# Gate logits with token columns moving, turned back once a batch, in a fused attention and expert kernel

## What was changed

The gate product is turned round. The stationary side is now the gate weight of a pair, 128 x 32 (16 columns of weights and 16 of zeros), and the tokens move: 128 at a time into four groups of 32 partitions, then the remaining 256 in four pieces of 64. The products of a pair lie in the bank as logits by token column, and VectorE copies or adds them into `logitsT` (128 x 192 instead of 128 x 96). Once for each batch, TensorE turns `logitsT` back with one transpose and two products against parts of the identity, and VectorE copies the result to `logits`; for the first batch beside step 18, for the second in the tail. The last pair keeps the old form and is added to the turned-back logits. `mean_parts` gets two buffers, and the copy into it waits for the transfer of two pairs ago instead of the last. Fourteen turns of the identity, whose result is not used, are added in the tail in three places. The clearing of `logits` is gone, and a clearing of the 16 extra weight columns is added on GpSimd.

```diff
-            gate_w = sb("gate_w", [P, KD, 2 * E], where=room)
+            gate_w = sb("gate_w", [P, KD, 32], where=room)
...
-            mean_parts = sb("mean_parts", [P, THIRD, 2, D], where=room)
+            mean_parts = sb("mean_parts", [P, 2, THIRD, 2, D], where=room)
...
-                    if n >= 2:
-                        dve.wait_ge(means_loaded[(n - 1) % VBUF], 16 * MEAN_LOADS * ((n + 1) // VBUF))
-                    nc.vector.tensor_copy(mean_parts[:].rearrange("p u h d -> p h u d"), mean_bank).then_inc(means_copied, 1)
+                    if n >= 3:
+                        dve.wait_ge(means_loaded[(n - 2) % VBUF], 16 * MEAN_LOADS * (n // VBUF))
+                    nc.vector.tensor_copy(mean_parts[:, n % 2].rearrange("p u h d -> p h u d"), mean_bank).then_inc(means_copied, 1)
...
             def add_logits(m, share):
-                dve.wait_ge(logits_added, m + 1)
-                b = m // (H // 2)
-                to = logits[:, b * TPB:(b + 1) * TPB, :].rearrange("p t e -> p (t e)")
-                nc.vector.tensor_tensor(to, to, share, ALU.add).then_inc(logits_added, 1)
+                if m >= 1:
+                    dve.wait_ge(logits_added, m)
+                if m % (H // 2) == 0:
+                    nc.vector.tensor_copy(logitsT[:], share).then_inc(logits_added, 1)
+                else:
+                    nc.vector.tensor_tensor(logitsT[:], logitsT[:], share, ALU.add).then_inc(logits_added, 1)
+
+            def logits_out(b, bank):
+                dve.wait_ge(logits_turned, b + 1)
+                nc.vector.tensor_copy(logits[:, b * TPB:(b + 1) * TPB, :], bank.rearrange("p (t e) -> p t e", t=TPB)[:, :, 0:2 * E]).then_inc(logits_copied, 1)
...
-            def gate_multiply(m, bank, first=0, end=TPB):
+            def gate_multiply(m, bank):
...
-                pe.wait_ge(gate_xT_ready, m + 1 + (first > 0))
-                for j in range(first, end):
-                    last = nc.tensor.matmul(bank[:, j * 2 * E:(j + 1) * 2 * E], xT_gate[:, j * P:(j + 1) * P], gate_w[:, m % (H // 2), :], start=True, stop=True)
+                pe.wait_ge(gate_xT_ready, m + 1)
+                w = gate_w[:, m % (H // 2), :]
+                for part in range(4):
+                    rows = slice(part * 32, (part + 1) * 32)
+                    nc.tensor.matmul(bank[rows, 0:P], w, xT_gate[:, part * P:(part + 1) * P], start=True, stop=True)
+                for part in range(4):
+                    rows, first = slice(part * 32, (part + 1) * 32), 4 * P + part * QB
+                    last = nc.tensor.matmul(bank[rows, P:P + QB], w, xT_gate[:, first:first + QB], start=True, stop=True)
+                last.then_inc(gate_multiplied, 1)
...
+            def turn_logits(b, bank):
+                pe.wait_ge(logits_added, H // 2 if b == 0 else PAIRS - 1)
+                nc.tensor.transpose(bank[:, 0:P], logitsT[:, 0:P], ident[:])
+                for half in range(2):
+                    pick = ident[:].rearrange("p (t h e) -> p t h e", t=2, h=2)[:, :, half, :]
+                    last = nc.tensor.matmul(bank[half * QB:(half + 1) * QB, P:P + 64].rearrange("p (t e) -> p t e", t=2), logitsT[:, P:P + QB], pick, start=True, stop=True)
+                last.then_inc(logits_turned, 1)
...
             weigh(STEPS - 2)
+            keep_warm(6, p45[:, 0:P])
             weigh(STEPS - 1)
             gate_turn(PAIRS - 1, 0, 4)
             pe.wait_ge(max_ready, STEPS)
-            gate_multiply(PAIRS - 1, last_gate_bank, 0, 4)
+            turn_logits(1, last_turned_bank)
+            keep_warm(4, p45[:, 0:P])
+            last_gate_multiply(0, 4)
             gate_turn(PAIRS - 1, 4, TPB)
-            gate_multiply(PAIRS - 1, last_gate_bank, 4, TPB)
-            pe.wait_ge(logits_added, PAIRS + 1)
+            keep_warm(4, p45[:, 0:P])
+            last_gate_multiply(4, TPB)
+            pe.wait_ge(logits_added, PAIRS)
```

More of the change, by code:

```diff
@@ L62 @@
 GM = TPB * 2 * E
+GT_COLS = TPB * 32
+LOGITS_AT = 18
 STAGES = 4
@@ L113, in build @@
             mean_rows = sb("mean_rows", [KC, VBUF, 2, D], where=room)
-            sb("to_last_pieces", [P, 5 * CW - 2 * S - 2 * THIRD * D - 64 - 32 - VBUF * 2 * D], where=room)
+            sb("to_last_pieces", [P, 5 * CW - 2 * S - 4 * THIRD * D - 64 - 32 - VBUF * 2 * D], where=room)
             x_out = sb("x_out", [P, 2, GROUPS, GU // 2, 4 * D], where=room)
@@ L133, in build @@
             recip = sb("recip", [P, 2, GU], where=room)
+            logitsT = sb("logitsT", [P, GT_COLS], where=room)
             probsT = sb("probsT", [KC, 2, GU * P], where=room)
@@ L201, in build @@
         gate_turned = sem("gate_turned"); gate_xT_ready = sem("gate_xT_ready")
-        gate_multiplied = sem("gate_multiplied"); logits_added = sem("logits_added")
+        gate_multiplied = sem("gate_multiplied"); logits_added = sem("logits_added"); logits_turned = sem("logits_turned"); logits_copied = sem("logits_copied")
         neg_abs_done = sem("neg_abs_done"); exp_done = sem("exp_done"); exp1_done = sem("exp1_done"); ln_done = sem("ln_done")
@@ L238, in build @@
         o_bank = [p67[:, 512 * i:512 * i + GU * VC].rearrange("x (u c) -> x u c", u=GU) for i in range(2)]
-        gate_bank = [p67[:, 512 * i + GU * VC:512 * i + GU * VC + GM] for i in range(2)]
+        gate_bank = [p67[:, BANK * i + GU * VC:BANK * i + GU * VC + GT_COLS] for i in range(2)]
+        last_turned_bank = p23[:, BANK:BANK + GT_COLS]
         last_gate_bank = p23[:, 0:GM]
@@ L466, in _ @@
             link(pool.memset(half_sums[:], 0.0))
+            link(pool.memset(gate_w[:, :, 2 * E:32], 0.0))
             for i in range(2):
@@ L676, in means_out @@
                 for u in range(THIRD):
-                    of = bass.AP(mean_parts, u * 2 * D, [[16 * row, 8], [1, 2 * D]])
+                    of = bass.AP(mean_parts, (n % 2 * THIRD + u) * 2 * D, [[16 * row, 8], [1, 2 * D]])
                     to = bass.AP(mean_rows, (WK + 8 * u) * put + n % VBUF * 2 * D, [[put, 8], [1, 2 * D]])
@@ L881, in normalise @@
                     dve.wait_ge(gate_multiplied, m + 1)
+                if c == LOGITS_AT:
+                    dve.wait_ge(logits_turned, 1)
                 nc.vector.tensor_scalar_add(totals[:, b], o_bank[b][:, :, D], EPS).then_inc(eps_added, 1)
@@ L884, in normalise @@
                     add_logits(m, gate_bank[b])
+                if c == LOGITS_AT:
+                    logits_out(0, gate_bank[b])
                 if c >= 2:
@@ L913, in _ @@
             nc.vector.memset(p01[:, AT + S:AT + S + WINDOW], 0.0).then_inc(zeros_done, 1)
-            nc.vector.memset(logits[:], 0.0).then_inc(logits_added, 1)
             q_part(0)
@@ L933, in _ @@
                 normalise(c)
+            logits_out(1, last_turned_bank)
+            dve.wait_ge(logits_copied, 2)
             dve.wait_ge(gate_multiplied, PAIRS)
-            add_logits(PAIRS - 1, last_gate_bank)
+            last_logits = logits[:, TPB:NT, :].rearrange("p t e -> p (t e)")
+            nc.vector.tensor_tensor(last_logits, last_logits, last_gate_bank, ALU.add).then_inc(logits_added, 1)
             row = lambda i: r_sc[:, i, :]
@@ L943, in _ @@
             dve.wait_ge(consts_done, 6)
-            dve.wait_ge(logits_added, PAIRS + 1)
+            dve.wait_ge(logits_added, PAIRS)
             link(nc.vector.tensor_copy(te(0), logits[:, :, E:2 * E]))
@@ L1233, in weigh @@
                     gate_multiply(m, gate_bank[b])
+                if c == LOGITS_AT:
+                    turn_logits(0, gate_bank[b])
             def first_means():
@@ L1252, in gate_turn, with last_gate_multiply, keep_warm @@
                 last.then_inc(gate_turned, 1)
-            def gate_multiply(m, bank, first=0, end=TPB):
+            def gate_multiply(m, bank):
                 if m == 0:
                     pe.wait_ge(small_loaded, 32)
-                pe.wait_ge(gate_xT_ready, m + 1 + (first > 0))
+                pe.wait_ge(gate_xT_ready, m + 1)
[7 more added lines that the diff above has]
+                last.then_inc(gate_multiplied, 1)
+            def last_gate_multiply(first, end):
+                pe.wait_ge(gate_xT_ready, PAIRS + (first > 0))
                 for j in range(first, end):
-                    last = nc.tensor.matmul(bank[:, j * 2 * E:(j + 1) * 2 * E], xT_gate[:, j * P:(j + 1) * P], gate_w[:, m % (H // 2), :], start=True, stop=True)
+                    last = nc.tensor.matmul(last_gate_bank[:, j * 2 * E:(j + 1) * 2 * E], xT_gate[:, j * P:(j + 1) * P], gate_w[:, (PAIRS - 1) % (H // 2), 0:2 * E], start=True, stop=True)
                 if end == TPB:
                     last.then_inc(gate_multiplied, 1)
+            def turn_logits(b, bank):
[5 more added lines that the diff above has]
+                last.then_inc(logits_turned, 1)
             pe.wait_ge(consts_done, 1)
-            def keep_warm(count):
+            def keep_warm(count, bank=warm_bank):
                 for i in range(count):
-                    nc.tensor.transpose(warm_bank, ident[:], ident[:])
```

(1 more changed line is left out.)

## The program it belongs to

```python
# attention, per batch b and head h (2 x 8), 768 queries, 64 wide
k_sum = k.reshape(B, H, nb, 32, D).max(axis=3)      # block maxima of the keys
v_sum = v.reshape(B, H, nb, 32, D).mean(axis=3)     # block means of the values
scores = [scale * q @ k.T within |i - j| < 16, scale * q @ k_sum.T + log(32)]
x = softmax(scores) @ [v, v_sum]                    # 1536 tokens x 512
# router
logits = x @ w_gate                                 # 512 x 8
noisy = logits + log1p(exp(x @ w_noise)) * noise
top-2 experts per token, softmax of the two
# experts: out[token] += weight * relu(x @ w1[e]) @ w2[e]   (8 experts, 512 -> 1024 -> 512)
# last layer: leaky_relu(x @ w_in) @ w_out                  (512 -> 2048 -> 512)
```

## Where the time went without the edit

| what | value |
|---|---|
| median of 3 runs | 790.17 us (789.31 to 792.08) |
| the profiled execution's own time | 792.09 us |
| its span | 790.5 us |
| TensorE (PE) busy | 763.1 us, 97% |
| VectorE (DVE) busy | 265.8 us, 34% |
| ScalarE (ACT) busy | 232.0 us, 29% |
| GpSimd (POOL) busy | 360.8 us, 46% |
| PE busy from 20 to 60 us | 34.14 of 40 us |
| PE busy from 100 to 150 us | 43.07 of 50 us, granted clock 0.87 |
| PE busy from 205 to 790 us | 581.39 of 585 us |

### Profiler output for the unedited kernel

How to read it: one execution, slowest core, us unless ns; L and a number is a source line. 1 busy time by engine, 2 the same in 40 slices (tenths; PEclk the granted TensorE clock), 3 DMA queues, 4 the chain that set the end, 5 groups by cost and what they waited for, 6 DMA issues and landing times.

```text
span 790.5 us, 12958 instructions
## 1 busy us (share of the span) xinstructions
PE 763.1 (97%) x4421; PEld 625.8 (79%) x4422; DVE 265.8 (34%) x486; ACT 232.0 (29%) x386; POOL 360.8 (46%) x308
## 2 busy tenths in 40 slices
PE   7799889999999999999999999999999999999998
PEld 6677755778888888888888888888888888888886
DVE  3877555212122221221212212246342333432223
ACT  4767654221222212212122121234222122222212
POOL 3388613568888697858478770820010001000000
PEclk9999969999999999999999999999999999999999
DMA  9798374994343635253352720452110101010001
GB/s 190 167 242 189 108 242 140 334 340 161 136 172 100 222 110 197 96 172 133 133 172 93 248 84 28 119 199 94 27 54 27 53 1 53 0 53 0 0 1 54
DMA packets 77041, 97.74 MB, mean 124 GB/s; under 512 B 45768, under 2 KB 49008, under 8 KB 76976
## 3 DMA queue, kind: packets, MB, share of 16 engines
q1 hardware_dynamic: 58832, 45.52, 20.6%
q0 software_dynamic: 12464, 43.79, 17.1%
q10 hardware_dynamic: 5712, 7.99, 2.7%
HBM read 75.43 MB, written 23.59 MB: 125 GB/s over the span
## 4 chain that ended last, share of the span: by engine, by line
PE 88%; DVE 6%; ACT 2%; issue 2%; DMA 1%; ACTq 0%; POOL 0%; DVEq 0%; POOLq 0%
PE p L1368 43%; PE p L1458 6%; PE p L1459 6%; PE p L1460 6%; PE p L1473 5%; PE p L1475 5%; PE p L1474 5%; PE p L1360 3%; PE p L1355 2%; PE p L1260 2%; DVE scores L856 1%; ACT scores L649 1%; PE p L1208 1%; DVE negmax L860 1%; PE p L1229 1%
## 5 line engine op out<-in xcount | busy, mean ns | idle before, releaser
L531 POOL TENSOR_TENSOR w_lo<-stage,w_hi 128x1024 fp32r<-128x1024 f32 x56 | 134.2, 2396 | 4.7
L1368 PE MATMUL p<-w_hi,xT_hi 128*128 x248 | 99.3, 400 | 2.0 <-issue 1.7
L1368 PE MATMUL p<-w_lo,xT_hi 128*128 x248 | 96.7, 390 | 0.0
L1368 PE MATMUL p<-w_hi,xT_lo 128*128 x248 | 96.7, 390 | 0.0
L1368 PE MATMUL p<-w_hi,hT_hi 128*128 x240 | 96.6, 402 | 0.0
L1368 PE MATMUL p<-w_lo,hT_hi 128*128 x240 | 93.9, 391 | 0.0
L1368 PE MATMUL p<-w_hi,hT_lo 128*128 x240 | 93.5, 390 | 0.0
L635 POOL DMA_INDIRECT y_pick<-y_by_tile,slots x20 | 19.2, 959 | 157.4 <-PE p L1445 132.4
L1458 PE MATMUL p<-f_xT_hi,w_hi 128*128 (+2 forms) x200 | 77.2, 386 | 0.8 <-DVE f_xT_lo L1085 0.8
L1459 PE MATMUL p<-f_xT_lo,w_hi 128*128 (+2 forms) x200 | 76.2, 381 | 0.0
L1460 PE MATMUL p<-f_xT_hi,w_lo 128*128 (+2 forms) x200 | 76.2, 381 | 0.0
(11 more groups left out here) (217 smaller groups left out, 1288.5 us busy)
## 6 DMA issues: line engine op xcount, KB each, us to landing
stage<-in_moe_w POOLq DMA_DIRECT2D x48, 512.0 KB, 4.1
stage<-in_moe_w SPq DMA_DIRECT2D x16, 512.0 KB, 5.1
y_by_tile<-y_row ACTq DMA_DIRECT2D x29, 256.0 KB, 2.0
x_by_tile<-x_ring SPq DMA_DIRECT2D x28, 256.0 KB, 4.9
x_row<-x_by_tile SPq DMA_DIRECT2D x28, 256.0 KB, 2.9
v_win<-in_v SPq DMA_DIRECT2D x8, 384.0 KB, 5.5
x_tokens<-x_out SPq DMA_DIRECT2D x12, 256.0 KB, 3.3
out<-f_y SPq DMA_DIRECT2D x9, 256.0 KB, 2.0
```

What stands on the lines that cost most here:

```text
L531: pool.tensor_tensor(w_lo[:, par, cols], stage[:, c % STAGES, :], w_hi[:, par, cols].bitcast(F32), ALU.subtract).then_inc(lo_split, 1)
L1368: last = nc.tensor.matmul(bank, a, w, start=(c == 0 and i == 0), stop=(c == left_hi.shape[1] - 1 and i == 2))
```

## Timing with the edit

New time over old: 0.9957, so close to no change.

The changed kernel takes 788.35 us (median of 20 executions, 785.58 to 796.66) against 791.75 us (789.19 to 795.35, also 20): the ratio is 0.9957, with a 95% interval of 0.994 to 0.9973, so about 3.4 us faster (2.1 to 4.8). The forecast was 6.6 us less than the 790.17 us that it started from, 783.6 us. The kernel is faster, and by little more than half of what was forecast. It lies 4.8 us above the forecast time: 3.2 us of that are missing from the gain, and 1.6 us lie between 790.17 us (3 executions) and 791.75 us (20 executions) for the kernel before. The profiled execution took 786.96 us.

What follows compares the result with a forecast made beforehand. Bound taken: a chain of short pieces between TensorE, VectorE and ScalarE in the first 108 us, no engine always full. Sum: 790.17 - 2.8 (loop) - 3.8 (tail, clock held) = 783.6 us; range 781.0 to 788.6 us.

Steps and rivals of the forecast that it cites:

- the gate product at 0.7 us: In the loop's chain: the turned gate product of a pair takes 0.7 us instead of 1.44 us.
- four in the loop: Of five gate products in the loop four count, the fifth starting while the chain waits for the last means: 2.8 us.
- 3.8 us for the tail: From 93 us to the last logits: with the full clock held, the tail takes near 11 us instead of 14.9 us.
- a big item of the tail: TensorE's clock, half from 96 us on before: denser products and fillers let full clock hold through the tail, chance 0.55.
- if the clock was lost: Clock drops at the same place in the tail: fillers eat the shorter products, tail 1 us longer, kernel 788.4 us.
- everything behind the logits moves forward whole: Behind the logits the routing chain and the expert products are untouched and start earlier by the whole gain.
- a safeguard: The second mean buffer in the loop only keeps the shorter loop from waiting for the transfer before; no gain counted.

## Afterwards

### Why the prediction was right in its direction and too high in its size

**The main cause of the gain is the turned gate product.** With it alone, without the filler turns (turns of the identity whose result nothing uses) and with the old wait for the transfer of the means, the kernel took 0.9944 of the time before (0.9925 to 0.9962), and the whole change 0.9957 (0.994 to 0.9973). The product fell from 1.44 to 0.46 us in the chain. Two things go with that in the trace. The stationary side has 32 columns instead of 128, and one load of it takes 108 ns instead of 192. And the products go to four column groups: the four with 128 moving columns take 0.35 us, 88 ns each, while twelve others of the same kernel, also with 128 moving columns, that all go to one column group take 2.80 us, 233 ns each. That the groups work side by side is inferred from this; the twelve also differ in that their contraction has 64 rows and that they add up in one place. The Trainium skill, "TensorE: Matmul & The Clock Gate", section "LDWEIGHTS (loading the stationary operand)", says that such a load goes by its columns and not by the contraction; by that a quarter of the columns would take a quarter of the time, and the trace has 108 of 192 ns, so it agrees in direction only. The same page of the Trainium skill, section "Measured speedup vs the span model", gives 2.38 times for three column tiles; 233 over 88 is 2.6 times for four here.

**Up to the logits the size was right, in part by luck.** The forecast put the gate product at 0.7 us, a saving of 0.7 us for each of four in the loop, 2.8 us, and counted 3.8 us for the tail. From the first gate product to the last spreading of the means it was 49.1, 48.8 and 48.6 us in three profiles without the change, and 45.6, 48.1, 45.3 and 45.9 us in four with it (the 48.1 us with a stretch at half clock in the loop): 2.6 us less in the mean. (Two more profiles, of kernels that differ from the changed one only behind the logits, have 44.3 and 45.7 us; with them it is 3.0 us.) From there to the logits it was 14.6, 11.7 and 12.0 us, mean 12.8, and is 9.0 us in all of them: 3.8 us less. The forecast counted this tail, from 93 us, as 14.9 us and expected near 11 us. It started from the longest of three profiles, 1.8 us above their mean, and expected an end that was nearly 2 us too long; that these two cancel is luck. Had it been made from another profile, the tail would have been put 2.6 to 2.9 us lower. That is the risk of a single trace in which the clock is half in the stage in question.

**The clock was a big item of the tail, but the turns were not what saved it.** The forecast let the tail become 1 us longer than before if the clock was lost. In the three profiles without the change 11.9, 4.5 and 3.4 us of the tail lay at half clock. With the turns alone in the kernel before the full clock held until the logits were complete, and the tail took 10.7 us; so from there the shorter products save 1.7 us, and the rest of the 3.8 us goes with the clock. But in the two profiles of the change without the turns the half clock began 7.2 and 7.6 us behind the last spreading of the means, no later than in two of the three profiles before (7.5 and 8.3 us), and the tail was nearly over by then: it took 9.2 us in both. It was 3.6 us shorter, not longer, and the turns bring 0.2 us more.

**The step that failed is that everything behind the logits moves forward whole.** From the logits to the ready token_of (the list of tokens of each tile, which starts the gathers), the two profiles of the kernel before need 20.1 us each. The three profiles of kernels with the whole change and the old order of transfers need 23.4, 21.1 and 22.3 us, 2.1 us more in the mean. In the traces two things go with it.

The first is a path that the logits don't start: the last store of x, then a copy of 1792 KB, then the fifth weight piece of the second expert, its split on ScalarE behind an exponential, and the low-part sums (products that form the low parts of these weights) that stand ahead of the token products in TensorE's order. The chain goes through it in the profile with 23.4 us, and in the two profiles without the turns, with 20.5 and 20.6 us. ScalarE began to split the piece 9.0 to 11.5 us after the issue of the copy in all ten profiles with the copy ahead, whether the piece itself was issued 0.6 or 4.9 us behind it, and 0.9 to 2.7 us after the copy had landed. The copy was issued 0.2 us ahead of the logits before, and 1.7 to 2.2 us behind them in the changed kernels. The Trainium skill, "DMA: Bandwidth & Descriptors", section "Queues, rings and completion order", says that on each transfer engine descriptors of one queue are taken in ring order; the late piece agrees with that.

The second is TensorE's clock. In the profiles with 21.1 and 22.3 us the chain goes from the logits over VectorE's routing to the counts, a small product on TensorE, and from there over three low-part sums, the first of which ran partly at half clock (up to 1.76 us for a part that takes 0.86). From the counts to the token products it took 9.1 and 10.3 us, against 7.7 us at full clock in a profile of the kernel before whose chain goes the same way. In the other profile of the kernel before VectorE's routing ended last. So these paths were nearly equal before the change, and the forecast looked at none but VectorE's routing.

**The filler turns put the half clock off instead of preventing it.** In the forecast, the turns and denser products were to keep the full clock, with a chance of 0.55, and they did: 1.00 from 93 to 108 us, where it had been 0.50 from 96 us on. But without the turns the changed kernel had its logits 54.57 us behind the first gate product, with them 54.58 us. And the clock fell to half a little later, between 108 and 118 us in four profiles, on the low-part sums: a sum's part took up to 1.76 us instead of 0.86 us. Without the turns, the half clock lay at 101.2 to 108.0 and at 98.5 to 105.3 us, and the three sums right ahead of the token products ran at full clock; token_of was then ready 20.5 and 20.6 us behind the logits, close to the 20.1 us of before. So by the traces most of the 2.1 us, 1.7 us, comes with the turns. With 18 further turns in the next idle stretch, the clock of the profiled execution fell at 120 us, for 10 us; in seven of twelve executions the mean clock was higher than in most of the changed kernel's, and the ratio stayed at 0.9953. The turns alone in the kernel before gave 0.9998. In the times, the kernels without the turns (0.9944 and 0.9949) lie below those with them (0.9951 to 0.9963), but the intervals overlap, so that the turns' cost is shown by the traces and not by the times.

**The sum with the measured terms:** 2.6 + 3.8 - 2.1 = 4.3 us, within the measured 3.4 us (2.1 to 4.8). What remains, 0.9 us, is not settled. The first gate product began at 44.2 to 46.8 us in four profiles with the old start, mean 45.7, and at 45.1 to 48.9 us in ten with the changed one, mean 46.8. That is 1.1 us later and would close the sum, but the profiles of either group have a standard deviation of 1.3 us, so that it can be chance; with the clearing on GpSimd moved away the start was no earlier (47.5 us). For the two kernels without the turns the same sum gives 6.8 us, where 4.0 and 4.4 us were measured (up to 5.9). So sums from single profiles are good to 2 or 3 us here, and the times decide.

**No single wait holds the part behind the logits.** With the copy moved behind the pieces, ScalarE's wait of 6.0 us was gone and the ratio was 0.9951, as without the move: the sums at half clock took the wait's place. With one sum moved ahead, but the copy in its place, the gain was lost (1.0001); in its trace TensorE waited 4.4 us for a bank that ScalarE empties behind the piece, and came back at half clock. With both moves and without the turns the ratio was 0.9915 and 0.9931 in two kernels, the lowest, with intervals that reach up to 0.9955. There the token products began 16.2 us behind the logits, sooner than in any other profile, and then ran mostly at half clock in both traces (about 4.8 us instead of 2.6 us).

**The second buffer for the means does nothing that can be seen.** With the old wait back, the ratio was 0.9944, and the stretch from the first gate product to the last spreading of the means took 45.1 us, as with the new wait (45.4 us, both without the turns). It was forecast as a safeguard, and the shorter loop didn't need it.

### What to carry to other kernels

When a stage is made shorter, look in the profile for the path that doesn't start at its end: here a queue of transfers whose first link is another result of the same stage. What it has to spare is the most that goes through at once. A small product with a narrow weight can be cheaper with the narrow side stationary in column groups and the long side moving; here it fell from 1.44 to 0.46 us. Filling idle time of TensorE with turns of the identity kept its clock in that place in these traces, and brought no gain in any kernel here, since the half clock came on later work. So time the kernel without them too.

### What the runs showed of the hardware that was not expected

In these profiles the half clock came in stretches of 3.4 to 17.1 us, at places that differ between executions of the same kernel: at 96 to 113 us only in one profile of the kernel before, and at 24 to 28, 103 to 113, 127 to 130 and 137 to 140 us in another. Over 68 executions of the kernel before, 0.001 less of mean granted clock, which is 1.6 us at half clock in 790 us, goes with 0.49 us more (correlation 0.80). So, as an estimate, some third of half-clock time shows in the kernel's time, and much of the spread of 789 to 796 us goes with it. Yet a higher mean alone is no gain: the kernel before with the fourteen turns had a mean clock of 0.9902 against 0.9878, and the same time.

One low-part sum of the weights put earlier in TensorE's order undid the whole gain (ratio 1.0001), though it filled a stretch in which TensorE had stood idle for 3.3 us. In its trace TensorE then idled 4.4 us at a later place, and 10 us at half clock followed in two stretches.
